# A second key buffer and a third value buffer for the first pair of batches, in a chained attention and two-MoE kernel

## The edit

The first pair gets a second key and a third value buffer in the last quarter of K's room (columns 72 to 95), which is free once K is staged; the second pair keeps its own in the staging tile. Both pairs now load keys and values two steps ahead and rotate them by the same rule (keys `n % 2`, values `g % 3`). The pad rows of the late buffers are zeroed by VectorE in both pairs. K is loaded in two transfers; the second, of the last quarter, waits in the second pair until the first pair's steps are through with the buffers that lie there, and GpSimd waits for it before the slices that use it.

```diff
--- before.py
+++ after.py
@@ -120,16 +120,20 @@
         biases, other = [flat[0:C, (2 + i * NE) * (N // C):(2 + i * NE + NE) * (N // C)].rearrange("p (c e) -> p c e", e=NE)
                          for i in range(2)]
 
-        late_k = flat[:, 2304 - H * W2:2304].rearrange("p (h x) -> p h x", x=W2)
-        late_v = flat[:, 2304 - H * W2 - DM:2304 - H * W2].rearrange("p (h d) -> p h d", d=D)
-        first_v = [V_all[:, i] for i in range(2)]
-        KN_of, V_of = [[KN_all], [KN_all, late_k]], [first_v, first_v + [late_v]]
+        LATE = H * W2 + DM
+        CUT = C - LATE // D
+        late = [K[:, CUT:, :].rearrange("p j d -> p (j d)"), flat[:, 2304 - LATE:2304]]
+        late_k = [r[:, DM:].rearrange("p (h x) -> p h x", x=W2) for r in late]
+        late_v = [r[:, 0:DM].rearrange("p (h d) -> p h d", d=D) for r in late]
+        KN_of = [[KN_all, late_k[u]] for u in range(NU)]
+        V_of = [[V_all[:, 0], V_all[:, 1], late_v[u]] for u in range(NU)]
         EXPERT_AT = (1, 6, 11)
 
         s_a = [sem(f"s_a{i}") for i in range(NSC)]
         s_qk = sem("s_qk")
         s_v = [sem(f"s_v{i}") for i in range(3)]
         s_late = sem("s_late")
+        s_k_rest = sem("s_k_rest")
         s_wg = sem("s_wg")
         s_const = sem("s_const")
         s_sq = sem("s_sq")
@@ -193,13 +197,12 @@
 
         def v_at(u, n):
 
-            slot = n % (2 + u)
-            return slot, n // (2 + u) + 1 + (STEPS // 2 if u and slot < 2 else 0)
+            g = u * STEPS + n
+            return g % 3, g // 3 + 1
 
         def k_at(u, n):
 
-            slot = n % (1 + u)
-            return slot, n // (1 + u) + 1 + (STATE_STEPS if u and slot == 0 else 0)
+            return n % 2, n // 2 + 1 + u * STATE_STEPS // 2
 
         LPS = -(-MID // (STEPS - NSC - 1))
 
@@ -246,16 +249,18 @@
                 if q_too:
                     sp.dma_start(Q.rearrange("p a b -> p (a b)"), q_v[u]).then_inc(s_qk, 16)
                 if k_too:
-                    sp.dma_start(K.rearrange("p a b -> p (a b)"), k_v[u]).then_inc(s_qk, 16)
+                    sp.dma_start(K[:, 0:CUT].rearrange("p a b -> p (a b)"), k_v[u, :, 0:CUT * D]).then_inc(s_qk, 16)
+
+            def load_rest_of_k(u):
+                if u:
+                    sp.wait_ge(s_y, u * STEPS - 1)
+                    sp.wait_ge(s_x, u * STEPS - 1)
+                sp.dma_start(K[:, CUT:].rearrange("p a b -> p (a b)"), k_v[u, :, CUT * D:]).then_inc(s_k_rest, 16)
 
             def load_v(u, n):
                 g, (c, bl) = u * STEPS + n, chunk_of(n)
                 slot = v_at(u, n)[0]
-                if g >= 2 and slot < 2:
-                    last = g - (2 if u == 0 or n < 3 else 3)
-                    sp.wait_ge(s_y, last + 1)
-                    sp.wait_ge(s_x, last + 1)
-                elif u and n >= 3:
+                if g >= 3:
                     sp.wait_ge(s_y, g - 2)
                     sp.wait_ge(s_x, g - 2)
                 sp.dma_start(V_of[u][slot][0:C], v_v[u * UB + bl, c]).then_inc(s_v[slot], 16)
@@ -272,14 +277,15 @@
 
                 c, bl = chunk_of(n)
                 slot = k_at(u, n)[0]
-                if u == 0 and n or u and n == 0:
-                    sp.wait_ge(s_x, u * STEPS + n)
-                elif u and n >= 2:
+                if n >= 2:
                     sp.wait_ge(s_x, u * STEPS + n - 1)
+                elif u and n == 0:
+                    sp.wait_ge(s_x, u * STEPS)
                 sp.dma_start(KN_of[u][slot][0:C], kd_in[u * UB + bl, c]).then_inc(s_kn[slot], 16)
 
             load_decays(0, SC_ORDER)
             load_qk(0, True, True)
+            load_rest_of_k(0)
             load_v(0, 0)
             load_gate()
             modality, bias, gates = router
@@ -301,14 +307,16 @@
                 for i in range(2):
                     sp.wait_ge(s_ks[i], 16 * (NST // 2) * (u + 1))
                 load_k(u, 0)
+                if u == 0:
+                    load_v(u, 1)
+                sp.wait_ge(s_t, staged((u + 1) * NST - 1))
                 if u:
                     load_v(u, 1)
-                    sp.wait_ge(s_t, staged(NU * NST - 1))
-                    load_k(u, 1)
+                load_k(u, 1)
                 for n in range(STEPS):
-                    if n + 1 + u < STEPS:
-                        load_v(u, n + 1 + u)
-                    elif u + 1 < NU:
+                    if n + 2 < STEPS:
+                        load_v(u, n + 2)
+                    elif n + 2 == STEPS and u + 1 < NU:
                         load_v(u + 1, 0)
                     if n >= 2:
                         store(u, n - 2)
@@ -318,11 +326,13 @@
                         load_decays(u + 1, SC_ORDER[0:2])
                     if n < STATE_STEPS:
                         swap_state(u, n)
-                    if n + 1 + u < STATE_STEPS:
-                        load_k(u, n + 1 + u)
+                    if n + 2 < STATE_STEPS:
+                        load_k(u, n + 2)
                     if u + 1 < NU:
                         load_decays(u + 1, SC_ORDER[2:4] if n == 0 else SC_ORDER[4:NSC] if n == 1 else ())
                         load_qk(u + 1, n == 2, n == 3)
+                if u + 1 < NU:
+                    load_rest_of_k(u + 1)
                 for n in range(STEPS - 2, STEPS):
                     store(u, n)
             sp.wait_ge(s_tf, NU * RING)
@@ -423,6 +433,8 @@
                     m, gm = m - 1, gm - 1
                     if m * STJ >= MID:
                         j, n, e = slice_of(m)
+                        if m * STJ + STJ > CUT:
+                            g.wait_ge(s_k_rest, 16 * (u + 1))
                         g.wait_ge(s_inv, gm + 1)
                         g.tensor_tensor(K[:, j:j + n, :], K[:, j:j + n, :], sq[:, gm % 2, 0, 0:n, :],
                                         ALU.mult).then_inc(s_sc, 1)
@@ -623,11 +637,10 @@
                         dve.tensor_tensor(P[:, hf], SC[hf][0:C, 0:HG * C].rearrange("p (h t) -> p h t", h=HG),
                                           mask[:].unsqueeze(1).to_broadcast([C, HG, C]), ALU.mult).then_inc(s_p, 1)
 
-                if u:
-                    for i in range(2):
-                        dve.wait_ge(s_ks[i], 16 * (NST // 2) * NU)
-                    dve.wait_ge(s_t, staged(NU * NST - 1))
-                    dve.memset(flat[PAD, 2304 - H * W2 - DM:2304], 0.0).then_inc(s_late, 1)
+                for i in range(2):
+                    dve.wait_ge(s_ks[i], 16 * (NST // 2) * (u + 1))
+                dve.wait_ge(s_t, staged((u + 1) * NST - 1))
+                dve.memset(late[u][PAD], 0.0).then_inc(s_late, 1)
 
                 def sum_state(n):
 
@@ -744,8 +757,8 @@
                     g, (c, bl) = u * STEPS + n, chunk_of(n)
                     v_slot, loads = v_at(u, n)
                     v_now = V_of[u][v_slot]
-                    if u and n == 1:
-                        pe.wait_ge(s_late, 1)
+                    if n == 1:
+                        pe.wait_ge(s_late, u + 1)
                     pe.wait_ge(s_v[v_slot], 16 * loads)
                     if g:
                         pe.wait_ge(s_yf, g)
```

## The computation

```python
B, H, S, D = q.shape          # 4, 8, 768, 48
mag = np.sqrt(a_re * a_re + a_im * a_im)
scale = np.minimum(mag, 0.999) / (mag + 1e-06)
a_re_n, a_im_n = (a_re * scale, a_im * scale)
for t in range(S):
    ar, ai = (a_re_n[:, :, t, :, None], a_im_n[:, :, t, :, None])
    new_re = ar * S_re - ai * S_im
    new_im = ar * S_im + ai * S_re
    kv = np.einsum('bhd,bhe->bhde', k[:, :, t], v[:, :, t])
    S_re, S_im = (new_re + kv, new_im)
    y[:, :, t] = np.einsum('bhd,bhde->bhe', q[:, :, t], S_re)
# x = y as (3072, 384); then per token: the best of 8 experts (384 -> 1024 -> 384, relu),
# weighted by its softmax; then the best 2 of 8 with noisy logits
```

## The kernel as it stood

| | |
|---|---|
| time, median of 3 | 1517.25 us (1515.54 to 1518.1) |
| the profiled execution's own time | 1524.6 us |
| its span | 1522.9 us |
| mean granted TensorE clock | 0.917 of full |
| TensorE busy | 1186.6 us, 78% |
| VectorE busy | 792.5 us, 52% |
| first pair's chunk steps | about 177 to 326 us |
| second pair's chunk steps begin | about 397 us |

### Its profile

The page is one execution under the profiler, slowest core; times in us unless marked ns, Lnnn a source line. Parts: engine busy times, 40 slices in busy tenths (PEclk is TensorE's granted clock), DMA queues, the critical chain, the costliest instruction groups (busy, mean ns, idle before and its releaser), DMA issues. The chain is left out here.

```text
span 1522.9 us, 26499 instructions
## 1 busy us (share of the span) xinstructions
PE 1186.6 (78%) x7793; PEld 1072.0 (70%) x7794; DVE 792.5 (52%) x1365; ACT 450.0 (30%) x851; POOL 455.0 (30%) x415
## 2 busy tenths in 40 slices
PE   0004678745788578999999955699999999999997
PEld 0003577634678467889999955598988889899996
DVE  8988689989533575342222239923352433422221
ACT  3106533117322612323232323122222222222221
POOL 2007622008311123332222210233342433433331
PEclk9999778769888669999999976899999999999999
DMA  9201393312477405111110024114324131321110
GB/s 290 46 0 70 119 290 80 73 33 86 133 207 203 155 12 182 42 33 33 37 37 27 14 86 166 36 58 139 125 72 142 57 130 56 125 69 56 52 42 1
DMA packets 106855, 137.56 MB, mean 90 GB/s; under 512 B 60678, under 2 KB 82909, under 8 KB 106288
## 3 DMA queue, kind: packets, MB, share of 16 engines
q1 hardware_dynamic: 86960, 89.54, 19.7%
q0 software_dynamic: 15520, 37.89, 7.9%
q10 hardware_dynamic: 4320, 9.44, 1.8%
HBM read 100.66 MB, written 35.78 MB: 90 GB/s over the span
## 5 line engine op out<-in xcount | busy, mean ns | idle before, releaser
L1115 PE MATMUL G<-WH,hH 128*128 x688 | 241.0, 350 | 11.5 <-DVE hL L1483 11.5
L1115 PE MATMUL G<-WLr,hH 128*128 x688 | 233.9, 340 | 0.0
L1115 PE MATMUL G<-WH,hL 128*128 x688 | 233.4, 339 | 0.0
L1099 PE MATMUL G<-WH,xH 128*128 x516 | 214.4, 416 | 15.8 <-DVE xL L1476 10.3
L1099 PE MATMUL G<-WLr,xH 128*128 x516 | 206.3, 400 | 0.0
L1099 PE MATMUL G<-WH,xL 128*128 x516 | 206.1, 399 | 0.0
L1204 ACT ACTIVATE hH<-TH 128x512 fp32r<-128x512 f32 x172 | 93.5, 596 | 356.8 <-PE TH L1124 356.8
L1209 ACT ACTIVATE room<-G 128x512 f32<-128x512 f32 x172 | 102.8, 598 | 277.8 <-PE G L1099 277.8
L1476 DVE TENSOR_TENSOR xL<-TX,xH 128x384 fp32r<-128x384 f32 x86 | 47.9, 557 | 241.5 <-ACT xH L1199 238.6
L1030 POOL DMA_INDIRECT xg<-x,idx x86 | 108.8, 1266 | 214.9 <-PE TX L1086 107.9
L1115 PEld LDWEIGHTS G<-WH,hH 128*128 128x128 f32 x688 | 130.1, 189 | 13.7 <-issue 13.6
(11 more groups left out here) (264 smaller groups left out, 2058.2 us busy)
## 6 DMA issues: line engine op xcount, KB each, us to landing
WL<-in_moe_w_dram SPq DMA_DIRECT2D x20, 1536.0 KB, 6.8
k_scaled<-stage SPq DMA_DIRECT2D x32, 288.0 KB, 2.1
WL<-in_moe_w_dram ACTq DMA_DIRECT2D x6, 1536.0 KB, 9.8
KN<-k_scaled SPq DMA_DIRECT2D x21, 288.0 KB, 3.8
WL<-in_a_re_dram SPq DMA_DIRECT2D x16, 288.0 KB, 4.7
WL<-in_a_im_dram SPq DMA_DIRECT2D x16, 288.0 KB, 5.5
WL<-in_q_dram SPq DMA_DIRECT2D x2, 2304.0 KB, 12.7
WL<-in_k_dram SPq DMA_DIRECT2D x2, 2304.0 KB, 14.3
```

Of the source, the lines that this page charges most:

```text
L1099: m = pe.matmul(G1[j][:], x[:, k * 128:(k + 1) * 128], w[:, bass.ds(slot, 1), at], start=(n == 0), stop=(n == 3 * KD - 1))
L1115: m = pe.matmul(G2[:, 0:DM], x[:, k * 128:(k + 1) * 128], w[:, bass.ds(slot, 1), at], start=(n == 0), stop=(n == 3 * KF - 1))
```

## A guess before measuring

VectorE was taken to bound the first pair's chunk steps. Idle times of 1.88 + 0.61 + 1.77 = 4.3 us saved, less 0.5 us of costs, gave about -3.8 us: 1513.4 us, range 1510.6 to 1517.0.

## Timing with the edit

About level: a run takes 0.22% less time than it did.

The kernel with the change took 1514.8 us (1511.15 to 1517.27, 12 runs) against 1517.35 us before (12 runs): ratio 0.9978, 95% interval 0.9968 to 0.9987, about 3.3 us faster. The profiled execution had a span of 1514.0 us (before 1522.9); of that difference of 8.9 us, 2.9 us are there when the second pair's steps begin, and the other 6.0 us, in the second pair and the expert layers, are scatter, as the experiments show.

A forecast was written before the change was run, and what follows sets the result against it.

The forecast's parts named there:

- Where the bound lies: First pair's sixteen chunk steps: VectorE bounds, back to back from about 222 us; only its idle times in steps 1 to 3 are winnable.
- 1.88 us for the second key buffer: Step 1, first pair: VectorE's 1.88 us idle, while TensorE waits 2.71 us for the second key chunk, goes with two key buffers.
- 0.61 + 1.77 us for the third value buffer: Step 3, first pair: VectorE's idle times for Y (0.61 us) and W (1.77 us) go when V is issued two steps ahead.
- The sum of 4.3 us: Steps 1 and 3, first pair: VectorE's idle times 1.88, 0.61 and 1.77 us all go, together 4.3 us.
- the early V "passes" the decay loads: Step 3, first pair: V issued two steps ahead gets past the decay loads, ending TensorE's 4.50 us wait for it.
- The added memset of the pad rows, 0.3 us: Start of the first pair: memset falls into VectorE's 1.32 us wait for the first scores; 0.3 us is left for it.
- the 0.5 us set aside for costs: First pair: 0.5 us set against the gain, 0.3 us for the pad-row memset and 0.2 us for the step 0 swap.
- The swap in step 0, 0.2 us by estimate: Step 0: the state swap shares the queues with two more loads and may land about 0.2 us later.
- the feared way to slower: Steps 0 to 3: state swaps queue behind more loads, VectorE waits; with late second-pair starts, about 1521 us; slower had 0.07.
- The second pair: Second pair: V for step 1 now waits for the end of staging, which should still be in time; no size given.

## Afterwards

### Why the prediction was right, and where its sum was not

**The outcome.** The change made the kernel 3.3 us faster (ratio 0.9978, interval 0.9968 to 0.9987), and 5.3 us in a second comparison (0.9965, 0.9952 to 0.9979). Forecast were 3.8 us. The main cause is that VectorE, which bounds the first pair's chunk steps, no longer idles in steps 1 and 3 for products of TensorE (Y and W) that themselves waited for a key or value chunk. In steps 1 to 4 it idled for them 4.26 us before and 4.49 us with only K's load cut in two transfers, 4.56 us with the third value buffer alone, 2.38 us with the second key buffer alone, and not at all in both traces of the change. From the sum X of step 0 to that of step 13 it took 120.74 and 122.15 us in the traces of the change, against 125.36 before and 124.90 with K's transfer cut in two.

**Where the bound lies: right.** From about 222 us on VectorE ran back to back before, and the seventh to ninth sums follow each other by 8.86 us in both kernels. From the sum of step 4 to that of step 13 it took 88.06 us before and 88.08 after; all of the gain lies ahead of that, 37.30 us against 32.66 from step 0 to step 4. It survives the scan and the staging that follow: against the trace of before 3.3 us at the last sum, 2.9 us at the start of the second pair's steps. Against the trace with K's transfer cut in two it is 1.6 and 1.2 us, since step 0 ran faster there (below): single traces give the sign of the gain at these places, and the times its size.

**The terms, 1.88 us for the second key buffer and 0.61 + 1.77 us for the third value buffer: right together, wrong apart.** The sum of 4.3 us met the measured shortening, 2.8 to 4.6 us between two traces with and two without both buffers. But the step of the argument that gave each buffer a share of its own does not hold. The third value buffer alone brought nothing (ratio 1.0002): in step 3 the key was issued as late as before, and TensorE waited 6.01 us for it instead of 4.50 us for V. The second key buffer alone brought nothing in time either (1.0005): it took the 1.88 us of step 1 away, and the V of the next step, issued behind the decays of step 0, then held TensorE for 4.53 us and VectorE for 0.74 + 1.64 us, in place of the 0.61 + 1.77 us of step 3. The two are in series on one path, and a step needs both of its chunks. These waits still leave the 1.88 us as a gain, and in the one trace of the key buffer alone the sums of steps 0 and 13 are 2.6 us closer than before, which its time does not show; that is unexplained.

**That the early V "passes" the decay loads: right, and it is the mechanism of step 3.** With the buffers of before and only the next pair's decays, Q and K issued some steps later, the V of step 3 was issued at 194.93 instead of 200.02 us and landed after 5.4 instead of 7.4 us, no Y waited, and the kernel was 2.1 us faster (0.9986, 0.9975 to 0.9998). In the change that V is issued at 191.84 us, ahead of the eight decay loads of step 1. Before, the 16 DMA engines were busy throughout from 195 to 208 us (a mean share of 1.02), while TensorE's wait for the V issued at 200.02 us lasted to 207.49 us:

```profile
195.00:208.00 13.00, 8.50 (x93) 7.99 (x94) 12.79 (x15) 4.56 (x9) 3.79 (x3) 0.76 1.02 282
```

The Trainium skill, "DMA: Bandwidth & Descriptors", section on queues, rings and completion order, says that on each DMA engine the descriptors of a ring are consumed in ring order. By that rule the parts of this V wait behind those of the decays issued ahead of it, and the trace agrees, with 7.4 us from its issue to its landing where the median V takes 3.8 us.

**The added memset of the pad rows, 0.3 us: it cost less than that, and something else cost more.** What varies in step 0 is TensorE's clock. From the memset of Z, with which a pair's steps begin, to the sum of step 0 it took 7.10 and 7.12 us without the added memset and 7.27 us with it, all three at a granted clock of 1.00 from 176 to 186 us; at 0.83 (in the trace of before, half of full speed from 178 to 181 us) it took 8.51 us without and 8.38, 8.38 and 8.51 us with it; at 0.66, in the first trace of the change, 9.64 us. So the memset costs 0 to 0.2 us, and the clock, which stood at half in that trace from 177 to 183 us, took another 1.1 us. In all five traces of kernels with the added memset one link of the scan also waits 0.47 us for VectorE's own link before it (at 319.42 us in the first trace of the change), and in none of the three without it. From the last sum to the second pair's memset of Z the five take 86.74 to 86.77 us and the three 86.33 to 86.35, which is the 0.4 us between 3.3 and 2.9. These kernels differ in more than the memset, and the cause was not tried. So the 0.5 us set aside for costs was near the 0.4 us lost here, but it was set aside for the memset and for a later swap in step 0, and not for this: that part of the forecast was luck.

**The swap in step 0, 0.2 us by estimate: did not happen.** VectorE waited 2.92 us for it after and 2.91 before. VectorE did wait for the swaps of steps 2 and 3, for 0.33 us in one trace of the change and for 0.74 + 1.05 us in the other, against 0.58 us before. So the feared way to slower, swaps that queue behind more loads, is seen in one trace of two and is small, 1.2 us.

**The second pair: no cost seen, as forecast.** It is shorter in the trace of the change by 3.5 us from its memset of Z to the end of attention, but the kernel with only K's transfer cut in two, whose second pair has the same steps as before, is shorter by 4.0 us there. This is scatter of the profiled execution of before. The rest, both expert layers, took 1011.1 to 1015.0 us in eight traces with the same code, 1013.6 before and 1011.1 in the first trace of the change. These 3.5 and 2.5 us are why the spans differ by 8.9 us and the times by 3.3.

### What to carry to other kernels

A step that needs two transfers is freed only when both come early: before giving each buffer a share of the gain, replay the step with that buffer alone and ask which wait ends last, and which later step's load then becomes the late one. Look at what is issued ahead of a late load before buying a buffer for it: issuing the large prefetches that have time behind the small loads that have none brought 2.1 us here without any room, where the change brought 3.3 (the intervals of the two overlap). And look for an effect in the stretch where it acts, in more than one trace, and add up the idle time of the engine that bounds it: the spans of two profiles differed by almost three times the change.

### What the runs showed of the hardware

The same 32 score matmuls of step 0 ran at either level of TensorE's clock: in 3.13 to 3.29 us at 2.4 GHz (granted 1.00 over step 0) in three traces and in 5.41 us at 1.2 GHz (granted 0.50 from 177 to 183 us) in another. By the sum of step 0 there are 2.4 us between this last, the first trace of the change (9.64 us from the memset of Z), and the kernel with the second key buffer and later prefetches (7.27 us), which has the added memset too. That is more than half of what the change gives. From 150 to 177 us, during the last staged slices, the granted clock had been 0.68, 0.81 and 0.68 in the three and 0.99 in the other. In the second trace of the change and with the second key buffer alone it had been 1.00 there, and step 0 ran at 0.83; but 0.81 there also went before a step 0 at 0.83 (third value buffer alone), so it is no sure sign. The windows of that stretch:

```profile
150.00:177.00 27.00, 17.66 (x90) 13.95 (x90) 23.33 (x24) 18.13 (x36) 23.19 (x20) 0.68 0.23 88
```

is the kernel with only K's load cut in two (step 0 at 1.00), and for the first trace of the change:

```profile
150.00:177.00 27.00, 11.53 (x90) 9.21 (x89) 23.31 (x24) 17.05 (x36) 23.16 (x20) 0.99 0.23 88
```

A key load of 288 KB cost TensorE 2.6 to 2.8 us of waiting in step 1 in the four traces with one key buffer. With the third value buffer alone one issued just behind the decays cost 6.01 us in step 3; it landed 7.3 us after its issue, where the median of that kernel's key loads is 3.8 us.
